# Opening of an attention and expert kernel: order of loads, of the first bits of k, and of two pairs of score steps

**Profiler page.** One profiled execution on the slowest core, in us unless ns is written; L12 is line 12 of the kernel. 1 busy time (PEld: TensorE's weight loads), 2 busy tenths in 40 slices (PEclk: granted clock), 3 DMA queues, 4 the chain that ended last, 5 costly groups with the idle time before them and its releaser, 6 DMA issues.

```text
span 643.9 us, 10659 instructions
## 1 busy us (share of the span) xinstructions
PE 623.9 (97%) x3203; PEld 548.4 (85%) x3203; DVE 412.0 (64%) x733; ACT 393.8 (61%) x604; POOL 355.1 (55%) x271
## 2 busy tenths in 40 slices
PE   8899999999999999999999999999999999999996
PEld 6688999898999998888888888888878889889885
DVE  5586878687878866443335777336777447777682
ACT  3457686778778778544445665446656462767761
POOL 5555696777879686365555444554445814322321
PEclk9699999999999999999999999999999989999999
DMA  7576677777858642344354444463534746999810
GB/s 190 129 160 162 153 197 172 186 189 157 213 124 227 149 134 75 92 129 130 114 149 146 163 130 163 130 226 123 158 117 137 234 166 214 402 397 401 286 54 26
DMA packets 75291, 111.17 MB, mean 173 GB/s; under 512 B 12017, under 2 KB 38987, under 8 KB 75260
## 3 DMA queue, kind: packets, MB, share of 16 engines
q1 hardware_dynamic: 72738, 106.12, 56.1%
q0 software_dynamic: 1600, 3.10, 1.3%
q10 hardware_dynamic: 922, 1.57, 1.1%
HBM read 76.58 MB, written 13.45 MB: 140 GB/s over the span
## 4 chain that ended last, share of the span: by engine, by line
PE 54%; issue 22%; POOL 14%; DVE 4%; ACT 3%; DMA 1%; POOLq 1%; SPq 0%; ACTq 0%; DVEq 0%
PE value_ps L780 12%; POOL wo_lo L1851 7%; PE bank L1030 6%; PE work_ps L729 5%; PE bank L856 5%; POOL wi_lo L1847 4%; PE score_ps L755 4%; PE score_ps L762 4%; PE bank L1070 3%; PE bank L1041 3%; POOL probs_lo L1803 1%; PE bank L1016 1%; DVE half_max L1413 1%; PE bank L867 1%; PE bank L866 1%
## 5 line engine op out<-in xcount | busy, mean ns | idle before, releaser
L1803 POOL TENSOR_TENSOR probs_lo<-probs,probs_hi 128x772 fp32r<-128x772 f32 x60 | 115.0, 1916 | 58.0 <-ACT probs L1153 57.6
L1413 DVE TENSOR_REDUCE half_max<-work_ps 128x1 f32<-128x384 f32 x180 | 97.7, 554 | 26.5 <-PE work_ps L729 22.3
L1146 ACT ACTIVATE probs_hi<-score_ps 128x768 fp32r<-128x768 f32 x96 | 78.0, 812 | 54.2 <-PE score_ps L762 53.7
L1851 POOL TENSOR_TENSOR wo_lo<-raw_rows,wo_hi 128x512 fp32r<-128x512 f32 x48 | 62.2, 1296 | 83.9 <-ACT wo_hi L1222 83.8
L1515 DVE TENSOR_TENSOR gf<-bank,sig 128x512 f32<-128x512 f32 x48 | 33.2, 691 | 97.9 <-ACT sig L1236 97.7
L1236 ACT ACTIVATE sig<-bank 128x512 f32<-128x512 f32 x48 | 28.7, 598 | 101.3 <-PE bank L856 101.3
L1847 POOL TENSOR_TENSOR wi_lo<-raw_rows,wi_hi 128x512 fp32r<-128x512 f32 x48 | 69.7, 1454 | 34.6 <-ACT wi_hi L1174 32.5
L780 PE MATMUL value_ps<-probs_hi,v_hi 128*128 128x386 f32 x192 | 66.5, 346 | 6.3 <-ACT den L1163 3.7
L729 PE MATMUL work_ps<-k_mask,q_mask 76*128 76x384 f32 x184 | 66.1, 363 | 1.6 <-DVE half_max L1413 1.2
L780 PE MATMUL value_ps<-probs_hi,v_lo 128*128 128x386 f32 x192 | 66.1, 344 | 0.0
L780 PE MATMUL value_ps<-probs_lo,v_hi 128*128 128x386 f32 x192 | 66.0, 344 | 0.0
(11 more groups left out here) (237 smaller groups left out, 1444.9 us busy)
## 6 DMA issues: line engine op xcount, KB each, us to landing
w_raw<-in_moe_w SPq DMA_DIRECT2D x8, 2048.0 KB, 13.2
raw_rows<-in_moe_w_in SPq DMA_DIRECT2D x48, 256.0 KB, 2.8
raw_rows<-in_moe_w_out SPq DMA_DIRECT2D x48, 256.0 KB, 2.7
w_raw<-in_moe_w SPq DMA_DIRECT2D x16, 512.0 KB, 3.6
w_more<-in_moe_w SPq DMA_DIRECT2D x4, 2048.0 KB, 13.7
q_hh<-hi_rows SPq DMA_DIRECT2D x30, 192.0 KB, 3.2
expert_rows<-pad_rows SPq DMA_DIRECT2D x19, 257.0 KB, 5.9
raw_q<-in_q SPq DMA_DIRECT2D x8, 384.0 KB, 3.2
```

The lines of the kernel that those rows point to most:

```text
L1146: act.activation(probs_hi[s % RING][:, :, 0:HALF], score_ps[s % 2][:, :, 0:HALF], ACT.Exp, scale=float(D) ** -0.5)
L1413: dve.tensor_reduce(half_max[a][:, x, h:h + 1], ps, AX.X, ALU.max).then_inc(work_free, 1)
L1803: pool.tensor_tensor(probs_lo[s % RING][:], full[:], probs_hi[s % RING][:].bitcast(F32), ALU.subtract).then_inc(probs_pool, 1)
L1851: pool.tensor_tensor(wo_lo[:, s, :], raw_out[:, s, :], wo_hi[:, s, :].bitcast(F32), ALU.subtract).then_inc(wo_ready, 1)
```

**Timings so far.**

- median of three runs: 644.15 us
- the profiled execution's own time: 646.16 us
- its span in the profile: 643.9 us
- PE (TensorE) busy: 623.9 us, 97% of the span
- DVE (VectorE) busy: 412.0 us, 64%
- ACT (ScalarE) busy: 393.8 us, 61%
- POOL (GpSimd) busy: 355.1 us, 55%
- granted TensorE clock, by 40ths of the span: `9699999999999999999999999999999989999999`

**Reference program.**

```python
def _attn_ref(q, k, v, proj):            # (2, 8, 768, 64) each, proj (64, 6)
    q_bits = (np.einsum('bhsd,dk->bhsk', q, proj) > 0).astype(np.int64)
    k_bits = (np.einsum('bhsd,dk->bhsk', k, proj) > 0).astype(np.int64)
    powers = 2 ** np.arange(n_bits)
    q_bucket = np.sum(q_bits * powers, axis=-1)
    k_bucket = np.sum(k_bits * powers, axis=-1)
    mask = q_bucket[:, :, :, None] == k_bucket[:, :, None, :]
    scores = scale * np.matmul(q, k.transpose(0, 1, 3, 2))
    scores = np.where(mask, scores, -1000000000.0)
    scores = scores - np.max(scores, axis=-1, keepdims=True)
    attn = np.exp(scores)
    attn = attn / (np.sum(attn, axis=-1, keepdims=True) + 1e-09)
    return np.matmul(attn, v).astype(np.float32)
...
def reference(**kwargs):
    attn_out = _attn_ref(**attn_kwargs)
    x = np.ascontiguousarray(attn_out.transpose(0, 2, 1, 3)).reshape(B * S, H * D)
    x = _moe_ref(x=x, **moe_kwargs)
    return _moe2_ref(x=x, **moe2_kwargs)
```

**Change tried.** Four things. In every pair, the scores of steps 2 and 3 are issued in a row in step 2, and those of 8 and 9 in step 8, before these steps' value products; steps 3 and 9 have none, and the places of the preparation and the choice of who makes which low part follow. In the opening, head 0's five copies are issued on SP ahead of the load of v, and head 1's five go to SP too, behind the load of the next raw q and k (they were on ACT's queue). The bits of k in the opening are three split products in place of a plain float32 one, and wait for k's low part, which GpSimd now makes before q's. In each pair's loads the next raw q and k move ahead of head 1's parts; on GpSimd the low parts of q and k move ahead of the step's exponentials.

```diff
--- before.py
+++ after.py
@@ -111,8 +111,8 @@
 
 
 
-PLACES = [(), (), (), (2, 6), (2, 6), (1, 4, 7), (1, 4, 7), (1, 4, 7), (1, 4, 7),
-          (0, 5, 8), (1, 4, 7), (1, 4, 7)]
+PLACES = [(), (), (), (1, 4), (2, 6), (1, 4, 7), (1, 4, 7), (1, 4, 7), (3, 8, 12),
+          (0, 2, 5), (1, 4, 7), (1, 4, 7)]
 LEFT_PLACES = [(1, 4, 7), (0, 6)]
 NX = len(_X)
 
@@ -121,7 +121,10 @@
 HIGH_AT = (2, 3), (0, 2)
 LOW_AT = (2, 3), (1, 2)
 VALUES_AT = 6, 3
-LOW_ON_DVE = (4, 5, 8, 9), (1, 2, 3, 4), (1, 3, 5, 7, 8, 9, 10, 11)
+LOW_ON_DVE = (4, 5, 8, 9), (0, 2, 3, 4), (0, 2, 3, 5, 8, 9, 10, 11)
+SCORES_OF = [[s] for s in range(STEPS)]
+SCORES_OF[2:4] = [2, 3], []
+SCORES_OF[8:10] = [8, 9], []
 LOW_ON_POOL = tuple(tuple(s for s in range(STEPS) if s not in mine) for mine in LOW_ON_DVE)
 
 
@@ -494,10 +497,10 @@
                 spread_key_masks(p + 1, 1 - u)
                 if not first:
                     spread_inverse(p - 1)
+                if after_hp is not None:
+                    load_qk(pair_heads(after_hp, u))
                 spread_parts(p + 1, 1 - u, 1)
                 lay_shift(p + 1, 1 - u, 0)
-                if after_hp is not None:
-                    load_qk(pair_heads(after_hp, u))
 
             def clear_rows(t0, count):
 
@@ -505,17 +508,18 @@
                     sp.dma_start(expert_rows[bass.ds((t0 + t) * P, P), :], pad_rows[:]).then_inc(pads_out, 16)
 
             load_qk(0, first_in)
-            sp.wait_ge(first_in[1], 16)
-            load_v(0)
             sp.wait_ge(hi_ready, NX)
             for dst, below, j in ((q_hh[0][0], 0, 0), (q_hh[0][0], 1, 0), (k_hl[0][0], 0, 1)):
                 part_to(sp, dst, below, hi_rows, j, 0, score_in[0])
+            sp.wait_ge(lo_ready, 2)
+            part_to(sp, k_hl[0][0], 1, lo_rows, 1, 0, score_in[0])
             sp.wait_ge(lo_ready, NX)
             part_to(sp, q_lm[0][0], 0, lo_rows, 0, 0, score_in[0])
-            part_to(sp, k_hl[0][0], 1, lo_rows, 1, 0, score_in[0])
+            load_v(0)
             sp.wait_ge(work_free, FIRST_AT[_J[3]] + 1)
             sp.wait_ge(own_features, NX)
             load_qk(pair_heads(0, 1))
+            parts_to(sp, 0, 1)
             load_next_v(0, 0, 0)
             attention_loads(0, 0, 0, 1, first=True)
             sp.dma_start(cst[:, C_EARLY:C_N], const[:, C_EARLY:C_N]).then_inc(rest_in, 16)
@@ -706,15 +710,19 @@
                 if turns > 2 and kind == "M" and x == 0:
                     pe.wait_ge(work_free, at(p, "J", 0, "k", h) + 1)
                 cols = slice(h * HALF, (h + 1) * HALF)
-                if kind == "J" and isinstance(p, int) and p == 0:
+                if kind == "J" and isinstance(p, int) and p == 0 and x == "q":
                     if h == 0:
-                        pe.wait_ge(first_in["qk".index(x)], 16)
-                    raw = raw_q if x == "q" else raw_k
-                    last = pe.matmul(bank[:, 0:HALF], proj_f[:, "qk".index(x), :], raw[:, cols], start=True, stop=True)
+                        pe.wait_ge(first_in[0], 16)
+                    last = pe.matmul(bank[:, 0:HALF], proj_f[:, 0, :], raw_q[:, cols], start=True, stop=True)
                 elif kind == "J":
                     j = "qk".index(x)
                     o = bank[:, 0:HALF]
-                    pe.wait_ge(lo_ready, NX * p + _X.index((x, h)) + 1)
+                    if isinstance(p, int) and p == 0:
+
+                        pe.wait_ge(proj_ready, 1)
+                        pe.wait_ge(lo_ready, h + 1)
+                    else:
+                        pe.wait_ge(lo_ready, NX * p + _X.index((x, h)) + 1)
                     pe.matmul(o, proj_hi[:, j, :], hi_rows[:, j, cols], start=True, stop=False)
                     pe.matmul(o, proj_lo[:, j, :], hi_rows[:, j, cols], start=False, stop=False)
                     last = pe.matmul(o, proj_hi[:, j, :], lo_rows[:, j, cols], start=False, stop=True)
@@ -789,7 +797,8 @@
 
                     if first:
                         todo = FIRST_TODO[s]
-                        places = [10 * i // len(todo) if s else 4 + 2 * i for i in range(len(todo))]
+                        products = 4 * len(SCORES_OF[s]) + 6
+                        places = [products * i // len(todo) if s else 4 + 2 * i for i in range(len(todo))]
                     else:
                         todo = [(0, idx) for idx in LEFT_TODO[s]] if s < len(LEFT_TODO) else []
                         places = list(LEFT_PLACES[s]) if s < len(LEFT_TODO) else []
@@ -805,9 +814,10 @@
 
                     place = 0
                     prepare(0)
-                    for _ in scores(p, u, s, kind):
-                        place += 1
-                        prepare(place)
+                    for of in SCORES_OF[s]:
+                        for _ in scores(p, u, of, kind):
+                            place += 1
+                            prepare(place)
                     if s >= LAG:
                         products = values(p, u, s - LAG, kind)
                     elif not first:
@@ -1194,22 +1204,20 @@
 
             act.dma_start(cst[:, C_MASK:C_EARLY], proj).then_inc(proj_in, 16)
             act.dma_start(ident, const[:, C_ID:C_ID + P]).then_inc(const_in, 16)
+            for x in "qk":
+                act.wait_ge(first_in["qk".index(x)], 16)
+                split_high(0, x)
             for x, raw, own in (("q", raw_q, q_mask[0]), ("k", raw_k, k_mask[0][0])):
-                act.wait_ge(first_in["qk".index(x)], 16)
                 for h in (0, 1):
                     cols = slice(h * HALF, (h + 1) * HALF)
                     act.copy(own[0:D, cols], raw[0:D, cols]).then_inc(own_features, 1)
-                split_high(0, x)
-            act.wait_ge(hi_ready, NX)
-            features_to(act, 0, 1)
-            parts_to(act, 0, 1, range(3))
             act.wait_ge(work_free, at(0, "J", 0, "k", 1) + 1)
             key_masks_to(act, 0)
             act.wait_ge(work_free, at(0, "J", 0, "q", 1) + 1)
             query_masks_to(act, 0, first=True)
+            act.wait_ge(hi_ready, NX)
+            features_to(act, 0, 1)
             split_values(0, 0)
-            act.wait_ge(lo_ready, NX)
-            parts_to(act, 0, 1, range(3, 5))
             pair(0, 0, None, kind=FIRST)
             with act.Fori(0, PAIRS // 2 - 1) as it:
                 pair(2 * it + 1, 1, it)
@@ -1768,13 +1776,13 @@
                     pool.memset(v_part[u][:, 0:KT, D:P].bitcast(F32), fill).then_inc(zeros_ready, 1)
                     pool.memset(v_part[u][:, KT:2 * KT, 0:D].bitcast(F32), fill).then_inc(zeros_ready, 1)
 
-            fill_values(0)
-            for x, raw in (("q", raw_q), ("k", raw_k)):
+            for x, raw in (("k", raw_k), ("q", raw_q)):
                 for h in (0, 1):
                     cols = slice(h * HALF, (h + 1) * HALF)
                     pool.wait_ge(hi_ready, _X.index((x, h)) + 1)
                     pool.tensor_tensor(lo_rows[:, "qk".index(x), cols], raw[:, cols],
                                        hi_rows[:, "qk".index(x), cols].bitcast(F32), ALU.subtract).then_inc(lo_ready, 1)
+            fill_values(0)
             fill_values(1)
             for i in (0, 1):
 
@@ -1821,10 +1829,10 @@
             def pair(p, u, hp_before, kind=STEADY):
                 first, last = kind == FIRST, kind == LAST
                 for s in range(STEPS):
+                    if not last and s in LOW_AT[kind]:
+                        split_low(p + 1, "qk"[LOW_AT[kind].index(s)])
                     if s in LOW_ON_POOL[kind]:
                         low_exponentials(p, s, kind)
-                    if not last and s in LOW_AT[kind]:
-                        split_low(p + 1, "qk"[LOW_AT[kind].index(s)])
                     if not last and s == VALUES_AT[kind] + 1:
                         for a in (0, 1):
                             low_values(p + 1, 1 - u, a)
```

**Forecast.** TensorE, busy for 97% of the span, was taken to bound the kernel; 0.95 + 1.39 + 3.5 + 2 - 0.8 = 7.0 us off 644.15 gave 637 us, range 631 to 644 us.

**Effect.** The edit cost 2.4% of the run time.

The changed kernel takes 658.31 us (median of four runs, 657.02 to 661.09) against 644.56 us for the kernel before (median of four, 640.8 to 645.86): a ratio of 1.0236, 95% interval 1.0193 to 1.0279. It is slower by 13.8 us. The profiled execution took 657.02 us, with a span of 654.8 us.

What follows compares the result with a forecast made beforehand.

Steps and rivals of the forecast that it cites:

- the third term of the sum: In the pairs: two scores in a row cover most of 3.7 us of value products' waits, less new waits: minus 2 us.
- the clock term: Behind the opening's gap: clock stays up instead of 0.56 for 11.60 us, that work taking nearer 8 us: minus 3.5 us.
- The opening's first gains: Opening: VectorE's masks and all behind them 0.95 us earlier; 1.39 us of idling before the first score product goes.
- that gap: Opening: TensorE's 1.39 us of idling before the first score product at 18.57, forecast to vanish with head 0's copies issued earlier.
- The 0.8 us: Opening: ScalarE may wait about 0.8 us for head 1's later copies before overwriting the high parts; counted against the gains.
- The 3.7 us of waiting for the sums of the head before: Value products' wait for the previous head's sums; two scores in a row were to cover most of it.
- The strongest way to the other side: Second of two scores waits about 0.8 us for exponentials in 16 places, 12.8 us, giving 650 us; slower by over 1%: 0.1.

**Why the prediction was wrong.**

The prediction was 637 us, with a range of 631 to 644 us; the changed kernel takes 658.3 us, against 644.6 us before. The main cause is this: with two steps' scores in a row, the maxima that TensorE waits for came late on VectorE in two places of every pair, once behind an operation that now took 1.96 us in place of 0.61, and once behind a low part that was moved ahead of them. Pairs 1 to 6 took 188.3 us in place of 177.5, that is 10.8 of the 13.8 us. The other 3 us lie in the opening (3.5 us, less 0.6 us that the last pair gained), where a copy that the change had put behind others lost more than the rest of the opening gained.

The step that failed is the third term of the sum, "minus 2 us" for the rows of scores: where it stood, pairs 1 to 6 measured plus 10.8 us, because the sum asked what TensorE's moved products wait for, and not what the other engines do earlier or in another order because of them. The second to fail is the clock term, "minus 3.5 us", which left out the copies that TensorE needs next.

- **The opening's first gains: right in the main.** It was forecast that VectorE's last mask would come 0.95 us earlier, as the six short products for k's bits would be out by about 8.4, and that 1.39 us of idling ahead of the first score product would go: 2.34 us. That product started at 16.50 in place of 18.57, 2.07 us earlier, and the idling was gone. But the bits were out at 9.48 and not at 8.4, where the plain ones had been out at 10.04; the last mask ended at 10.20 in place of 10.78, 0.58 us earlier. The six products took 2.47 us, hardly less than the plain ones' 2.53.

- **The clock: right in kind, lost by a step that was left out.** The forecast took 3.5 us from a clock that would stay up without that gap. But it looked only at what the first score product waits for. The next products of TensorE need the features of head 1 (copies of the high parts of its q and k into the mask tiles), and the change puts these copies behind the mask copies on ScalarE's queue: the last was issued at 14.25, landed at 23.1, and TensorE idled for 5.09 us. In that wait the clock fell, and it was 0.53 of full speed on average from 18.6 to 30.2. With these two copies issued first and nothing else altered, the kernel took 650.7 us, the clock in that stretch was 1.00, and pair 1 began at 49.86 in place of 57.81 (54.27 in the kernel before). So the opening was worth 4.4 us, near the forecast's 0.95 + 1.39 + 3.5 - 0.8 = 5.0, and this one order of issue turned it into a loss of 3.5. With all else that lost put back too, 1.93 us of the gain lay ahead of the first score product (2.34 forecast) and 2.40 us between it and pair 1 (3.5 - 0.8 = 2.7 forecast). The 0.8 us stood for ScalarE's wait for head 1's later parts. In the changed kernel that wait is covered by the 5.09 us; with the features first ScalarE waited 0.6 to 2.4 us there. The features were not in the sum at all.

- **The row of steps 8 and 9: the wait fell as forecast, and a larger one took its place.** The 3.7 us of waiting for the sums of the head before vanished. But with the scores of step 9 issued earlier, GpSimd's difference, which needs their exponentials, began 0.30 us ahead of VectorE's normalising operation, where it had begun 0.12 us behind it. That operation then took 1.96 us in place of 0.61, the maxima behind it came late, and TensorE idled for about 1.24 us in each steady pair; step 10 took 3.79 us in place of 2.30. With GpSimd's difference of step 9 cut to 2 of 386 columns and nothing moved, the operation took 0.61 us again, the wait for these maxima fell from 9.0 to 1.3 us, and step 10 to 2.44 us. With head 1's copies first and the raw loads put back, setting steps 8 and 9 apart took pairs 1 to 6 from 188.7 to 182.4 us, and the kernel from 649.5 to 644.7 us.

- **The row of steps 2 and 3: a helper that moved with it.** The second of two scores must not wait for a low part on VectorE, so the change moved VectorE's share from step 1 to step 0, ahead of the last maxima of the pair. With steps 8 and 9 apart, head 1's copies first and the raw loads put back (644.7 us), TensorE waited 9.5 us in 8 places for the maximum of a row. With that low part made after the maxima, the scores still in a row, the wait was 0.8 us and the kernel took 638.7 us, 0.94% faster than the kernel before (0.64 to 1.24%). With the scores of 2 and 3 apart instead it took 639.6 us. The prediction did not price this move.

- **The raw loads moved up: a wait, but no time that could be shown.** They were not in the sum. They put 768 KB ahead of a 3 KB copy of the maxima, the shift row, which the next pair's scores need. In the changed kernel nobody waited for it; once the normalising operation was short, TensorE waited 4.9 us in 4 places for it. But put back beside the feature copies, the order of loads changed the time by 1.2 us (650.69 to 649.46 us), and with steps 8 and 9 apart as well by 1.3 us (646.05 to 644.72 us), both within the runs' spread.

- **The strongest way to the other side: right sign, wrong mechanism.** It said that the second of two scores would wait for exponentials, 0.8 us in 16 places, 650 us. The profile after lists no wait of TensorE for exponentials.

Put together: with all four of these parts back in their old order (steps 8 and 9, steps 2 and 3 with their low part, head 1's features, the raw loads), what is left of the change (head 0's parts ahead of v, split products for k's bits, head 1's parts on SP, GpSimd's order) took 639.6 us, a ratio of 0.9938 (0.9904 to 0.9971), about the 4.4 us that the opening was worth. None of these last four was run alone, so how they share the gain is open. Open too is a rest of 2.6 to 3.9 us in the profiled executions: in the two best runs (the one of 638.7 us and this one) pairs 1 to 6 still took 180.1 and 181.4 us against 177.5 in the kernel before, the latter with a stretch at half clock.

**What to carry to other kernels.**

When a change moves one engine's work earlier, list what the others then do earlier, and look for pairs of VectorE and GpSimd operations on SBUF that were only just in order: here 0.12 us ahead or 0.30 us behind made 0.61 or 1.96 us. A copy let ahead in a queue is paid for by what stands behind it, so for each queue name the next reader of every copy that moves back, not only of the one that moves up. A delay removed may uncover a wait that lay beside it (for the shift row from none to 4.9 us), which may or may not cost time: judge parts of a change in a square of runs, two at a time, before summing them.

**What the runs showed of the hardware.**

The exclusion of VectorE and GpSimd works both ways, with sizes that repeat from pair to pair: VectorE second took 1.96 us in place of 0.61 and ended 0.42 us after GpSimd's operation; GpSimd second took 4.36 us for two differences that take 3.70 when it is first.

A fall of the clock followed waits of TensorE in the middle of the kernel too. In the run with all four parts back in their old order (639.6 us), ScalarE's high part of q came late behind a raw load (idle 2.60 us), TensorE waited 1.15 us at 114.8 and 1.11 us at 116.9, and the clock fell for the next stretch. Windows of that run (stretch, its us, busy us of PE, PEld, DVE, ACT, POOL, granted clock, DMA share, GB/s):

```profile
113.00:116.00 3.00, 1.85 (x12) 1.41 (x10) 1.96 (x5) 2.48 (x5) 1.26 (x3) 1.00 0.52 169
116.00:119.00 3.00, 1.89 (x8) 1.59 (x9) 0.96 (x1) 2.95 (x7) 3.00 (x3) 0.90 0.47 103
119.00:122.00 3.00, 3.00 (x11) 3.00 (x11) 1.19 (x2) 1.50 (x3) 2.63 (x3) 0.54 0.52 132
122.00:124.00 2.00, 2.00 (x14) 2.00 (x12) 1.45 (x3) 1.90 (x4) 0.00 (x0) 1.00 0.61 128
```

The clock was 0.54 of full speed, the level of 1.2 GHz, although TensorE was busy throughout that stretch, and that pair took 32.5 us where the two behind it took 29.25 each, the two waits included. Single waits for the maximum of a row did the same in three other runs: 1.90 us (head 1's copies first), 2.02 us (steps 8 and 9 apart) and 2.28 us (both), each followed within about 1 us by some 3 us at half clock. Windows of the first, whose wait ended at 150.04:

```profile
148.00:151.00 3.00, 1.10 (x7) 0.96 (x7) 1.87 (x4) 1.76 (x3) 2.58 (x3) 1.00 0.29 66
151.00:154.00 3.00, 3.00 (x12) 3.00 (x11) 1.04 (x2) 2.92 (x6) 2.17 (x3) 0.51 0.30 67
```

A single wait of 0.98 us at 59.5 in the kernel before, the waits of 1.24 us in every pair after the change, and waits of 1.59 to 1.70 us in the run with steps 8 and 9 apart, head 1's copies first and the raw loads put back did not lower it. With step 9's low part cut a wait of 1.52 us for the shift row did (ending at 212.30; clock 0.50 from 214 to 217), so the length of a wait alone does not decide it. All this is order in time: only in the opening was such a wait taken away, by issuing head 1's copies first, and there the clock stayed at 1.00.
